# Spreading the third pass's combining of results over seven tiles instead of four

## The diff under test

`COLS` is how many token columns a tile combines in passes 0 to 2. For the third pass it goes from 7 (tiles 2 to 5) to 4 (tiles 2 to 8), and all later side work of that pass follows. `MARK[2]`, the first marking step, moves from three steps behind `COUNT[2]` to two, so that places and the first marks share a step. By the formulas:

| step of the third pass | before | after |
|---|---|---|
| tiles that combine | 2 to 5 | 2 to 8 |
| SCORE | 6 | 9 |
| COUNT | 7 | 10 |
| MARK (two steps) | 10, 11 | 12, 13 |
| LIST | 12 | 14 |
| STEPS | 13 | 15 |

```diff
--- before.py
+++ after.py
@@ -290,12 +290,12 @@
 
 
 
-        COLS = (2, 2, 7)
+        COLS = (2, 2, 4)
         FIRST = (0, 3, 2)
         LAST = tuple(FIRST[p] + TP // COLS[p] - 1 for p in range(PASSES - 1))
         SCORE = (LAST[0] + 2, LAST[1] + 1, LAST[2] + 1)
         COUNT = (SCORE[0] + 4, SCORE[1] + 1, SCORE[2] + 1)
-        MARK = (COUNT[0] + 2, COUNT[1] + 3, COUNT[2] + 3)
+        MARK = (COUNT[0] + 2, COUNT[1] + 3, COUNT[2] + 2)
         BATCH = 8
         FIRST_MARKS = 16
         GROUPS_MARKED = (2, 2, 1, 2)
```

## The computation

```python
def _moe_ref(x, w_gate, w_noise, noise, w1, w2):
    noisy_logits = x @ w_gate + np.log1p(np.exp(x @ w_noise)) * noise
    top2 = np.argpartition(-noisy_logits, 2, axis=1)[:, :2]
    ...
    for e in range(E):
        for k in range(2):
            mask = top2[:, k] == e
            h = np.maximum(x[mask] @ w1[e], 0.0)
            out[mask] += top2_w[mask, k, None] * (h @ w2[e])

def _moe2_ref(x, w_gate, w1, w2):
    expert_idx = np.argmax(x @ w_gate, axis=1)
    ...
    for e in range(E):
        mask = expert_idx == e
        h = np.maximum(x[mask] @ w1[e], 0.0)
        out[mask] = gate_w[mask, None] * (h @ w2[e])
```

## The kernel as it stood

| | before |
|---|---|
| time, median of 3 runs | 1124.84 us (1115.07 to 1125.4) |
| time of the profiled execution | 1111.96 us |
| its span | 1110.2 us |
| mean granted TensorE clock | 0.978 |
| PE, PEld busy | 94%, 88% |
| DVE, ACT, POOL busy | 71%, 51%, 43% |

### Profiler output for the unedited kernel

How to read it: one execution, slowest core, us unless ns; L and a number is a source line. 1 busy time by engine, 2 the same in 40 slices (tenths; PEclk the granted TensorE clock), 3 DMA queues, 4 the chain that set the end, 5 groups by cost and what they waited for, 6 DMA issues and landing times.

```text
span 1110.2 us, 30041 instructions
## 1 busy us (share of the span) xinstructions
PE 1047.7 (94%) x7694; PEld 977.1 (88%) x7695; DVE 792.0 (71%) x1433; ACT 562.0 (51%) x1199; POOL 479.4 (43%) x515
## 2 busy tenths in 40 slices
PE   3999899999999999999999999999889889999996
PEld 3779699898999899999999989999779879999996
DVE  8998999999488755456666776555678966555663
ACT  2335245555544445445665444444775546555652
POOL 1000355656444345444544444445444535444551
PEclk9998899999999999999999999999999899999999
DMA  8439342333323243345564333334895735443420
GB/s 263 129 98 266 83 134 84 113 100 113 105 77 99 83 114 88 103 137 155 170 187 144 99 91 94 109 92 136 278 258 150 187 91 149 134 128 109 111 77 17
DMA packets 103578, 143.02 MB, mean 129 GB/s; under 512 B 27245, under 2 KB 81853, under 8 KB 103276
## 3 DMA queue, kind: packets, MB, share of 16 engines
q1 hardware_dynamic: 84700, 99.74, 30.9%
q0 software_dynamic: 18832, 42.74, 13.1%
HBM read 110.74 MB, written 34.40 MB: 131 GB/s over the span
## 4 chain that ended last, share of the span: by engine, by line
PE 75%; DVE 10%; issue 6%; DMA 4%; ACT 2%; DVEq 2%; ACTq 0%; POOL 0%; SPq 0%; POOLq 0%
PE ps_y L2067 19%; PE ps_y L2073 10%; PE ps_h L2004 8%; PE ps_h L2008 6%; PE ps_h L2005 6%; PE ps_h L2011 6%; PE ps_h L1992 4%; PE ps_h L1824 3%; PE ps_y L2094 2%; PE ps_x L1981 2%; PE ps_x L1982 2%; DVE h_lo L1165 2%; DMA row<-in_moe_w_dram 1%; DMA out_dram<-y,write_now 1%; PE ps_y L2100 1%
## 5 line engine op out<-in xcount | busy, mean ns | idle before, releaser
L2067 PE MATMUL ps_y<-w_hl,h_hi 128*128 128x400 f32 (+1 forms) x1296 | 357.6, 360 | 1.4 <-ACT h_hi L1634 1.1
L1165 DVE SCALAR_TENSOR_TENSOR h_lo<-ps_h,h_hi 128x512 fp32r<-128x512 f32 x392 | 250.6, 685 | 141.6 <-ACT h_hi L1634 136.3
L1634 ACT ACTIVATE h_hi<-ps_h 128x512 fp32r<-128x512 f32 x358 | 196.1, 595 | 212.2 <-PE ps_h L1992 138.5
L2073 PE MATMUL ps_y<-w_hl,h_lo 128*128 128x200 f32 (+1 forms) x1296 | 284.3, 260 | 2.0 <-DVE h_lo L1165 2.0
L2067 PEld LDWEIGHTS ps_y<-w_hl,h_hi 128*128 128x128 f32 x1296 | 236.0, 188 | 2.0 <-ACT h_hi L1634 1.5
L2073 PEld LDWEIGHTS ps_y<-w_hl,h_lo 128*128 128x128 f32 x1296 | 227.6, 191 | 4.2 <-DVE h_lo L1165 4.1
L623 POOL DMA_INDIRECT row<-x_rows,read_now x126 | 141.9, 1126 | 186.1 <-issue 159.5
L2004 PE MATMUL ps_h<-xa_hi,w1a_hi 128*128 128x256 f32 x648 | 197.2, 304 | 5.4 <-issue 3.7
L2008 PE MATMUL ps_h<-xa_lo,w1a_hi 128*128 128x256 f32 x648 | 185.0, 285 | 0.7 <-DVE xa_lo L1144 0.6
L2005 PE MATMUL ps_h<-xa_hi,w1a_lo 128*128 128x256 f32 x648 | 183.8, 284 | 0.0
L2011 PE MATMUL ps_h<-xb_hh,w1b_hl 128*128 128x256 f32 x648 | 182.7, 282 | 0.0
(11 more groups left out here) (266 smaller groups left out, 1674.6 us busy)
## 6 DMA issues: line engine op xcount, KB each, us to landing
w_raw<-in_moe_w_dram SPq DMA_DIRECT2D x32, 768.0 KB, 5.1
w1a_raw<-in_moe_w_dram SPq DMA_DIRECT2D x32, 512.0 KB
w1b_raw<-in_moe_w_dram SPq DMA_DIRECT2D x64, 256.0 KB
x_pad<-in_x_dram SPq DMA_DIRECT2D x2, 2688.0 KB, 10.5
x_rows<-tok SPq DMA_DIRECT2D x7, 512.0 KB, 3.3
x_rows<-tok SPq DMA_DIRECT2D x14, 256.0 KB
scaled_rows<-tok SPq DMA_DIRECT2D x14, 256.0 KB
scaled_rows<-tok SPq DMA_DIRECT2D x4, 896.0 KB, 7.8
```

The costliest lines, as they stand in the source:

```text
L1165: nc.vector.scalar_tensor_tensor(out=h_lo[:, i * GF:(i + 1) * GF, :], in0=ps_h[:, i, :].rearrange("p (f t) -> p f t", f=GF), scalar=0.0, i ...
L1634: act.activation(h_hi[:, i * GF:(i + 1) * GF, :], ps_h[:, i, :].rearrange("p (f t) -> p f t", f=GF), ACT.Relu).then_inc(h_hi_ready, 1)
L2067: nc.tensor.matmul(first, h_hi[:, i, cols], both_w, start=(i == 0), stop=False)
L2073: last = nc.tensor.matmul(second, h_lo[:, i, cols], high_w, start=False, stop=(i == FC - 1))
```

## On the chip

New time over old: 1.0073, so slower.

| | before | after |
|---|---|---|
| time, median of 18 runs | 1115.36 us (1111.93 to 1125.4) | 1126.03 us (1119.35 to 1132.92) |
| ratio after to before | | 1.0073, 95% interval 1.0052 to 1.0094 |
| profiled execution | 1111.96 us | 1130.96 us |
| its span, mean granted clock | 1110.2 us, 0.978 | 1129.2 us, 0.968 |

The account below looks back on a forecast made before the run. It took TensorE (94% busy) to bound the kernel. A gain of 5 to 7 us against a net loss of 8 to 12 made 4 us slower than 1124.8: 1129 us forecast, from 1116 to 1141.

Parts of the forecast that it names:

- A step that no tile covers: Third pass: its 14 tiles are numbered 0 to 13; side work ended at tile 12 and would now end at step 14.
- The bare chain behind the last tile: End of third pass: last find, table and list follow tile 13's results, so some 10 to 11 us stand bare.
- Net loss: End of third pass: bare chain less the old 2.79 us wait and its slow clock, 8 to 12 us lost.
- The slow clock behind the wait: After the wait for gathered rows: the old slow clock (0.83) goes, but a longer idle stretch brings slow clock too.
- Four columns lighten the half tiles: Half tiles 2 and 4 of the third pass: four columns for seven save about 2 us in each.
- The DMA crowd relaxes: Combining tiles, DMA 98% busy, a result held back 4.23 us: the same bytes over seven tiles gain 2 to 3 us.
- Later side work: Third pass: tiles 6 to 8 take back about 1 us; marking moves from tile 10 to 12 and 13, about even.
- The whole gain: Third pass: lighter half tiles and relaxed DMA, less what later tiles take back, 5 to 7 us gained.
- The sum: Whole kernel: gain and net loss together make it 4 us slower than 1124.8 us.

## Review

### Why the prediction was right on the direction, and which terms it missed

**The cause.** The change makes the third pass's side work end at step 14, but that pass has only 14 tiles, 0 to 13. The list of rows that the fourth pass gathers by is therefore written after the last tile, and TensorE stands idle for it: it waits 14.8 us for the first gathered rows, where it waited 2.8 us. Two runs that moved only the marks and the list show it. With seven columns a tile kept and the list at step 14 the wait was 15.1 us and the kernel took 1.0109 times the time of before; with the list at step 13 the wait was 9.2 us and the ratio 1.0058. The whole change has 1.0073, which is 8.1 us.

**"A step that no tile covers."** Right. The number of tiles was read from the trace (the next pass's first weight split comes only behind the fourteenth result), and it decides the direction: 13 side steps end a tile ahead of the pass's end, 15 end behind it. The cost begins earlier, as the list at step 13, in the last tile, already gave 1.0058.

**The bare chain behind the last tile, said to be 10 to 11 us.** Right in its parts and too short as a whole. From the result of the last tile to the list the forecast had 3.0 us and the trace shows 927.55 - 924.30 = 3.25; from the list to the transposes it had 6.2 and the trace shows 933.88 - 927.55 = 6.33. (Its parts add up to 9.2 us to the transposes and 9.9 to the first copy, a little under the 10 to 11 that it went on with.) What it lacked stands ahead of both: the last find (TensorE's products over the marks, from which the list is read) ended at 919.1, but the result started at 924.30, 5.2 us later, of which VectorE waited 5.11 us because it may not overwrite its buffer before the previous tile's scatter has landed. 5.2 + 3.25 + 6.33 is the 14.8 of the wait. The scatter was late because GpSimd, which issues it, was held up by VectorE: its copy took 2.30 us for 0.18, and its second issue 4.63 us for 0.98, in both cases while VectorE ran marks or a weight split with both inputs in SBUF. With the same marks put a little later in the same tile the issue took 1.77 us and the wait was gone.
**Net loss, said to be 8 to 12 us.** Measured about 13. From tile 12's result to the first of the next pass it is 39.0 us after and 21.5 before, 17.6 more by the unrounded times; both finds, 2.15 us each, stood ahead of tile 12's result before and stand behind it now, which is 4.3 of it and no loss. 17.6 - 4.3 = 13.3. The wait for rows alone is 14.8 - 2.8 = 12.0. The slow clock behind the wait came as said, but cost no more than before: TensorE ran at 0.50 for 6 to 7 us in either kernel (from 914 to 920 us before, from 933.9 to 940.7 after).

**Four columns lighten the half tiles, about 2 us in each of two.** Right as to the mechanism, about half in size: TensorE's waits for the rows of half tiles fell from 5.1 to 2.9 us over the pass, 2.2 us for the 4 forecast. These are the rows of the waits view (us in total, times, longest) of the third pass, before and then after:

```profile
PE ps_h L2036 <- ACT tok_T L1640: 5.1, 3, 3.2
```

```profile
PE ps_x L1981 <- DMA row<-scaled_rows,read_now: 14.8, 1, 14.8
...
PE ps_h L2036 <- ACT tok_T L1640: 2.9, 3, 2.0
```

**The DMA crowd relaxes, worth 2 to 3 us.** Wrong. The DMA share did fall, from 98% to at most 90% in any 20 us, but the results didn't wait less for scatters. The rows of VectorE's waits up to the marks (from the start of the pass to 890 us before, to 900 us after), before and then after:

```profile
DVE y L1203 <- DMA out_dram<-y,write_now: 7.7, 3, 4.2
```

```profile
DVE y L1203 <- DMA out_dram<-y,write_now: 13.4, 5, 5.1
```

7.7 us in three waits became 13.4 us in five. Over the eight profiles of this study these waits are 7.7 to 12.0 us with seven columns and 9.2 to 13.4 with four, so no relief is shown. The term also took a wait of VectorE for one of TensorE: in the third pass before, TensorE itself waited for such a result once, for 0.4 us.

**Later side work, said to be about even.** Wrong, and this is the largest miss on the side of the gain. From tile 5 to tile 12 TensorE idled 3.4 us before and 7.5 after. After, it waited for VectorE's low parts (3.9 us in all) and weight splits (2.5 us) there, the longest time (2.7 us) behind the first marks, which now come right behind the places. Rows of TensorE's waits up to tile 12's result, before and then after:

```profile
PE ps_y L2073 <- DVE h_lo L1165: 1.3, 2, 0.8
```

```profile
PE ps_y L2073 <- DVE h_lo L1165: 3.9, 3, 2.7
```

With seven columns kept and only that shared step brought in, TensorE had the same 2.7 us wait.

**The whole gain, said to be 5 to 7 us.** By results it is about 3.8: at tile 12 the changed kernel is 8.1 us ahead, of which the 4.3 us of finds are only put off. But it isn't the gain that was forecast. Up to tile 5 TensorE idled 10.1 us before and 7.2 after, and so it was in all eight profiles: 9.5 to 10.1 us with seven columns, 6.2 to 7.2 with four. That part, about 3 us, is shown. By tile 12 the later side work had eaten it: 13.6 us idle before and 14.7 after, and 13.6 to 15.7 against 14.3 to 16.0 over the profiles. What is left of the lead is in good part the clock, 0.96 before and 1.00 after from tile 5 to tile 12, an estimate of 0.04 x 74.2 us of busy time = 3 us. The same holds with the list at step 14 in both, where the stretch from the second pass's last result to the fourth's first took 183.5 us with seven columns and 176.8 with four: idle to tile 12 is 14.8 and 14.7 us, the clock 0.94 and 0.99. Whether spreading keeps the clock up or luck does isn't shown, since one kernel with seven columns had 0.98 and one with four 0.94.

**The sum.** The forecast netted 4 us of loss; the timed difference is 8.1, with an interval of 5.8 to 10.5. In the profiles the gain was put too high (the DMA term and the later side work) and the loss too low by the scatter wait, so the misses point the same way. The scatter wait isn't all of it: two variants of the changed kernel without that wait (the marks a little later in the last tile; the small stores in two parts instead of four) still had that stretch 6.3 and 6.8 us longer than before, and took 1.0080 and 1.0067 times its time, not to be told from 1.0073. That the forecast time, 1129 us, lies so near the measured 1126 is luck: it stands on 1124.8 us for the kernel before, the median of three runs, and 18 runs gave 1115.4. A base 9.5 us too high made up for a loss put too low; the same 4 us on the right base would have given 1119.4.

**What stays open.** Which of two copies that begin alike against VectorE's marks is held up isn't explained, and the scatter wait was seen in one profiled execution of each kernel; how many of the 18 timed runs have it isn't known. Nor is it shown what sets the clock in the tiles. Whether the later step is the whole of it, with the list covered and the side steps on roomy tiles, wasn't tried: starting the combining one tile earlier, to put the list in tile 13, gave 1.0110, with the places in a tile that has all three weight splits (15.8 us) and a mean clock of 0.94 up to tile 12.

### What to carry to other kernels

Side work that must be finished before the next stage has a deadline in tiles: count the tiles that really run, from the trace, and treat each step past the last one as bare time, about the whole chain from its last input to the first product (here 12 us more idle time for two steps). Spread such work only into slack that ends before the deadline, and look at which tiles the later steps then meet. When a bare chain is summed, add what releases its first link, here a scatter of the tile before, not only its links. And price a wait only where the engine that bounds the kernel has it.

### What the runs showed of the hardware

- In the changed kernel GpSimd's issue of an indirect DMA takes about 1 us alone and 4.63 us beside three marks and a weight split of VectorE (0.60 + 0.94 + 0.60 + 1.74 us), all with two SBUF inputs. Beside VectorE's low parts, which read one input from PSUM, it took 0.98 us.
- A waiting GpSimd instruction may get in behind the first of such VectorE instructions or only behind the last: two copies of the same form, both begun 0.33 us into the first of three marks, took 0.47 us and 2.30 us.
- In the kernel with its marks a little later, a store of 3.5 KB in 4-byte pieces, issued at 915.82, held the gather behind it until 919.63: 3.8 us for almost no bytes.
- After 14.8 us of idling TensorE came back at its lower clock level (0.50 of full, 1.2 GHz) and ran at it from 933.9 to about 940.7; matmuls of 256 columns followed each other every 0.21 us, later every 0.12.
